# Second attention head's operands written in place from a direct load; the splitting of x moved among the last hidden tiles of the experts

## What was changed

The second head (index 1) is no longer loaded once, split and moved. It is loaded twice, on both halves of the partitions, into the space of the first weights (`second_raw`), and ScalarE and VectorE write its operands in place, as for the first head. Its projection, mask bits and mask rows come later in the plan (the plan's steps 3.67 to 4.89; before, they stood at about step 0 to 3). Head 3 takes the spare room that head 2 had; other entries of the plan move by up to three steps. At the last expert unit of each batch (7 and 15) ScalarE splits the next pass's x among the hidden tiles of pair 1 instead of among the next unit's weights, and GpSimd writes three of the seven low parts. The second weights are split in the order of the pairs, and at unit 16 GpSimd splits the first four hidden tiles between the two halves of the second weights; the first `second` of each pair waits for that pair's half alone. The diff, cut to its core:

```diff
...
-        "move_high": -7.69,
-        "move_low": -6.17,
-        "experts": [-4.78, -4.3, -0.67],
-        "first_head": [-0.05, -0.05, -1.68, -3.16, -2.49],
-        "second_head": [-1.9, -1.9, -1.9, -1.9, -2.03, -1.9, -1.9, -1.1, -1.27, -1.1, -2.27, -1.1],
-        "third_head": [-6.15, -3.61, -4.78, -6.21, -6.62, -3.53, -4.05, 0, 0, 0, 0, -0.25],
+        "low_qk": [-10.12, -9.58],
+        "move_high": -4.69,
+        "move_low": -4.09,
+        "experts": [-1.77, 2.45, 2.39],
+        "first_head": [-4.56, -4.46, -4.36, -4.26, -4.16],
+        "second_load": -5.44,
+        "second_high": [-3.78, -3.58, -3.09],
+        "second_low": [-4.42, -3.94, -3.84],
+        "second_head": [3.79, 4.19, 3.67, 4.49, 4.89],
+        "third_head": [-7.05, -4.41, -4.78, -4.91, -6.33, -4.38, -4.9, 0, 0, 0, 0, -0.25],
+        "fourth_head": [-12.75, -6.31, -6.58, -4.11, -5.43, -6.28, -6.8, 0, 0, 0, 0, 0],
...
-    X_LOW_ON_GPSIMD = (1, 3, 5)
+    X_LOW_ON_GPSIMD = ((1, 3, 5), (0, 1, 2), (0, 1, 2), ())
...
+    W2_ORDER = [pair + HK * n for pair in range(PAIRS) for n in range(MT // HK)]
+
+    def x_among_hidden(s):
+
+        return s + 1 in FIRST_OF_PASS and UNITS[s][0] == "expert"
...
+        second_raw = [w1_raw[:].rearrange("p t n -> p (t n)")[:, S * n:S * n + S] for n in range(2)]
...
+                elif stage == "second_load":
+
+                    for n, (src, loaded) in enumerate(((kT, second_k_loaded), (qT, second_q_loaded))):
+                        for rows in (TOP, BOTTOM):
+                            e.dma_start(second_raw[n][rows, :], src[1]).then_inc(loaded, 16)
...
-                if pair == 0 and g == 0:
-                    e.wait_ge(w2_low_done, MT * s + MT)
+                if g == 0:
+                    e.wait_ge(w2_low_done, MT * s + MT // HK * (pair + 1))
...
-                elif stage == "low_qk" and key[0] == 1:
-                    cols = columns(key[1])
-                    e.wait_ge(kq_high_done, 1)
-                    e.scalar_tensor_tensor(out=kq_raw[:, cols], in0=kq_raw[:, cols], scalar=kq_scale[:], in1=kq_hi[:, cols].bitcast(F32),
-                                           op0=ALU.mult, op1=ALU.subtract).then_inc(early_low, 1)
+                elif stage == "second_low":
+                    raw_k, raw_q = second_raw
+                    if key[0] == 0:
+                        e.wait_ge(second_k_loaded, 32)
+                        e.tensor_scalar(km_ops[:, 1, :], raw_k, SCALE, None, ALU.mult).then_inc(second_k_high, 1)
+                    elif key[0] == 1:
+                        e.wait_ge(second_k_high, 1)
+                        e.scalar_tensor_tensor(out=k_ops[TOP, 1, :], in0=raw_k[TOP], scalar=SCALE, in1=km_ops[TOP, 1, :].bitcast(F32),
+                                               op0=ALU.mult, op1=ALU.subtract).then_inc(second_k_low, 1)
+                    else:
+                        part = q_ops[BOTTOM, 1, :]
+                        e.wait_ge(second_q_high, 1)
+                        e.tensor_tensor(part, raw_q[BOTTOM], part.bitcast(F32), ALU.subtract).then_inc(second_q_low, 1)
...
-                        for k in range(FACTORS):
-                            if max(0, k - 1) == g:
+                        on_vector = [k for k in range(FACTORS) if k not in X_LOW_ON_GPSIMD[FIRST_OF_PASS[s + 1]]]
+                        for n, k in enumerate(on_vector):
+                            if max(0, n - 1) == g:
                                 low_x(FIRST_OF_PASS[s + 1], k)
...
+                elif stage == "second_high":
+                    raw_k, raw_q = second_raw
+                    if key[0] == 0:
+                        e.wait_ge(second_k_loaded, 32)
+                        e.activation(k_ops[BOTTOM, 1, :], raw_k[BOTTOM], ACT.Copy, scale=SCALE).then_inc(second_k_bottom, 1)
+                    elif key[0] == 1:
+                        e.wait_ge(second_q_loaded, 32)
+                        e.activation(q_ops[:, 1, :], raw_q, ACT.Copy).then_inc(second_q_high, 1)
+                    else:
+                        e.activation(qm_ops[TOP, 1, :], raw_q[TOP], ACT.Copy).then_inc(second_q_mask, 1)
...
+                        if m == 1 and x_among_hidden(s):
+                            for k in range(3):
+                                high_x(FIRST_OF_PASS[s + 1], k)
                         for n in range(4):
+                            if m == 1 and x_among_hidden(s):
+                                high_x(FIRST_OF_PASS[s + 1], 3 + n)
                             split_hidden(s, m, n)
...
-                        if s + 1 in FIRST_OF_PASS and i < FACTORS:
+                        if s + 1 in FIRST_OF_PASS and i < FACTORS and not x_among_hidden(s):
                             high_x(FIRST_OF_PASS[s + 1], i)
...
+            def early_low_x(r, k):
+                e.wait_ge(x_high_done, FACTORS * r + k + 1)
+                e.tensor_tensor(x_lo[:, k, :, :], b_raw(r, k), x_hi[:, k, :, :].bitcast(F32), ALU.subtract).then_inc(early_x_low, 1)
+
+            def low_second(s, n):
+                t = W2_ORDER[n]
+                e.wait_ge(w2_high_done, MT * s + n + 1)
                 e.tensor_tensor(w2_lo[:, t, :], w2_raw[:, t, :], w2_hi[:, t, :].bitcast(F32), ALU.subtract).then_inc(w2_low_done, 1)
...
                         low_weights(s, *divmod(i, FACTORS))
-                    for t in range(MT):
-                        low_second(s, t)
+
+                    first_hidden_first = s == EXPERT_UNITS
+                    for n in range(MT):
+                        if n == MT // HK and first_hidden_first:
+                            for i in range(4):
+                                low_g(s, 0, i)
+                        low_second(s, n)
                     for m in range(PAIRS):
                         for n in range(4):
-                            if kind == "ffn":
+                            if kind == "ffn" and not (m == 0 and first_hidden_first):
                                 low_g(s, m, n)
+                    if s + 1 in FIRST_OF_PASS:
+                        for k in X_LOW_ON_GPSIMD[FIRST_OF_PASS[s + 1]]:
+                            early_low_x(FIRST_OF_PASS[s + 1], k)
                 due = [divmod(i, FACTORS) for i in range(early_weights(s + 1))] if s + 1 < len(UNITS) else []
                 for i, factor in enumerate(due):
...
```

More of the change, by code:

```diff
@@ L56, in build @@
         "score": [0, 0, 0, 0, 0, 0],
[L57 to L60, removed]
+        "find_max": [0.36, 0.86, 0.48, 0.14, 0.43, 0.21],
+        "exponentiate": [1.33, 0.95, 1.21, 1.06, 1.21, 1.21],
+        "normalise": [4.46, 3.46, 4.03, 3.78, 3.47, 2.88],
+        "find_unmatched": [3.11, 3.49],
         "add_epsilon": [3.75, 3.61],
[L62 to L66, removed]
+        "invert": [4.32, 3.74],
+        "turn": [6.3, 6.17, 5.98, 6.3, 6.3, 5.98, 6.75, 6.17, 5.98],
+        "high_turned": [6.67, 6.78, 6.39, 6.71, 6.78, 6.44, 6.92, 6.51, 6.11],
+        "low_turned": [6.97, 7.22, 6.63, 6.97, 6.9, 6.79, 6.61, 6.9, 6.72],
+        "attend": [10.83, 11.42, 11.7, 10.79, 10.99, 12.13],
         "copy_lowpart": [12.24, 12.64],
-        "assemble": [12.66, 12.92],
-        "load_qk": -9.95,
+        "assemble": [12.53, 12.79],
+        "load_qk": -10.01,
         "scale_k": -10.19,
         "high_qk": -10.12,
-        "low_qk": [-10.12, -9.5],
-        "move_high": -7.69,
-        "move_low": -6.17,
-        "experts": [-4.78, -4.3, -0.67],
-        "first_head": [-0.05, -0.05, -1.68, -3.16, -2.49],
-        "second_head": [-1.9, -1.9, -1.9, -1.9, -2.03, -1.9, -1.9, -1.1, -1.27, -1.1, -2.27, -1.1],
-        "third_head": [-6.15, -3.61, -4.78, -6.21, -6.62, -3.53, -4.05, 0, 0, 0, 0, -0.25],
+        "low_qk": [-10.12, -9.58],
[9 more added lines that the diff above has]
+        "fourth_head": [-12.75, -6.31, -6.58, -4.11, -5.43, -6.28, -6.8, 0, 0, 0, 0, 0],
         "project": [-3.86, -2.74],
@@ L81, in build @@
         "mask_rows": -1.66,
-        "load_v": 2.36,
+        "load_v": 2.39,
         "high_v": 5.02,
[L84 to L89, removed]
+        "low_v": 5.43,
+        "load_first": [5.18, 8.69, 11.18, 13.8, 52.84, 53.39, 58.82, 59.98],
+        "sum_weights": [20.65, 25.3, 27.41, 31.34],
+        "split_weights": [26.54, 30.81, 31.49, 38.58, 40.36, 41.84, 47.0, 48.86, 50.86, 52.86, 54.86, 56.86, 58.86, 59.22],
+        "split_second": [71.1, 76.93, 85.04, 85.96],
+        "sum_x": [62.5, 68.65, 76.32, 79.34],
         "high_x": [97.24, 97.7, 97.99, 98.19, 98.39, 98.79, 99.05],
         "low_x": [97.24, 97.84, 98.04, 98.24, 98.44, 98.57, 99.04],
-        "product": [98, 98.85, 99, 99.5, 100.49, 100.5, 101.82, 105.2, 105.4, 105.6, 105.8, 106, 106.2, 106.4],
+        "product": [
+            98.28, 99.13, 99.28, 99.78, 100.77, 100.78, 102.1, 105.48, 105.68, 105.88, 106.08, 106.28, 106.48,
+            106.68,
+        ],
         "copy_first": [99.19, 105.68],
@@ L97, in build @@
         ],
-        "high_hidden": [104.2, 104.3, 104.4, 104.5, 106.4, 106.8, 107, 107.27],
```

(97 more changed lines are left out.)

## The computation

```python
# attention: 2 batches x 8 heads, 768 tokens, head size 64
q_bits, k_bits = (q @ proj > 0), (k @ proj > 0)        # 6 bits each
mask   = q_bucket[:, :, :, None] == k_bucket[:, :, None, :]   # equal bit patterns
scores = where(mask, q @ k.T / sqrt(64), -1e9)
attn   = softmax(scores) @ v                           # -> x [1536, 512]
# four experts, hidden size 1024, each token weighted by its domain probabilities p
x = sum(p[:, e:e+1] * (relu(x @ w1[e]) @ w2[e]) for e in range(4))
# feed-forward, hidden size 2048
h = x @ w_in
g = where(h >= 1, h, where(h <= -1, 0, (h + 1)**2 / 4))
return g @ w_out
```

## Baseline

| | before |
|---|---|
| time, median of 3 (range) | 1015.67 us (1015.54 to 1016.33) |
| the profiled execution: time, span | 1016.0 us, 1014.2 us |
| TensorE matmul (PE) busy | 985.9 us, 97% |
| GpSimd (POOL) busy | 750.5 us, 74% |
| VectorE (DVE) busy | 715.6 us, 71% |
| ScalarE (ACT) busy | 560.8 us, 55% |

### Its profile

One profiled execution on the slowest core, in us unless ns is written; L12 is line 12 of the kernel. 1 busy time (PEld: TensorE's weight loads), 2 busy tenths in 40 slices (PEclk: granted clock), 3 DMA queues, 4 the chain that ended last, 5 costly groups with the idle time before them and its releaser, 6 DMA issues.

```text
span 1014.2 us, 16742 instructions
## 1 busy us (share of the span) xinstructions
PE 985.9 (97%) x5600; PEld 946.7 (93%) x5600; DVE 715.6 (71%) x1191; ACT 560.8 (55%) x1266; POOL 750.5 (74%) x827
## 2 busy tenths in 40 slices
PE   4999999998999999999999999999998999999998
PEld 3998999998999999999999999999996998889987
DVE  5899999998665556657866555666685567875664
ACT  4899999997343333433524333243365555775553
POOL 3788899996247866679765787666979589897782
PEclk8899999999999999999999999999998999999999
DMA  8454555520422112221232211222112221122301
GB/s 193 126 140 123 128 144 140 138 52 1 146 84 83 42 43 84 84 84 35 63 133 84 84 45 39 83 85 83 44 41 84 83 84 37 48 84 84 119 27 63
DMA packets 41973, 85.35 MB, mean 84 GB/s; under 512 B 4384, under 2 KB 7072, under 8 KB 41888
## 3 DMA queue, kind: packets, MB, share of 16 engines
q1 hardware_dynamic: 41568, 83.89, 27.5%
q10 hardware_dynamic: 320, 0.39, 0.1%
HBM read 63.40 MB, written 3.17 MB: 66 GB/s over the span
## 4 chain that ended last, share of the span: by engine, by line
PE 79%; POOL 8%; DVE 5%; ACT 3%; issue 2%; SPq 1%; DMA 1%; ACTq 0%; POOLq 0%; DVEq 0%
PE psum L670 35%; PE psum L639 29%; PE psum L739 5%; PE psum L726 5%; POOL w_lo L1153 3%; PE psum L712 2%; PE psum L714 2%; DVE probsT_lo L947 2%; POOL w_lo L1173 1%; DVE row_negmax L938 1%; PE psum L693 1%; POOL x L1188 1%; POOL h_lo L1178 1%; ACT x_hi L1015 1%; DMA v_raw<-in_v 1%
## 5 line engine op out<-in xcount | busy, mean ns | idle before, releaser
L639 PE MATMUL psum<-x_hi,w_hi 128*128 128x384 f32 x672 | 225.5, 335 | 2.6 <-issue 1.9
L639 PE MATMUL psum<-x_hi,w_lo 128*128 128x384 f32 x672 | 224.7, 334 | 0.0
L639 PE MATMUL psum<-x_lo,w_hi 128*128 128x384 f32 x672 | 224.6, 334 | 0.0
L1153 POOL TENSOR_TENSOR w_lo<-w_sums,w_hi 128x256 fp32r<-128x256 f32 x192 | 150.9, 792 | 57.8 <-ACT w_hi L998 57.6
L1153 POOL TENSOR_TENSOR w_lo<-w_raw,w_hi 128x256 fp32r<-128x256 f32 x144 | 117.5, 816 | 100.2 <-ACT w_hi L998 100.1
L670 PE MATMUL psum<-h_hi,w_hi 128*128 128x384 f32 x512 | 171.1, 334 | 1.3 <-POOL w_lo L1173 1.3
L670 PE MATMUL psum<-h_lo,w_hi 128*128 128x384 f32 x512 | 171.0, 334 | 0.0
L670 PE MATMUL psum<-h_hi,w_lo 128*128 128x384 f32 x512 | 171.0, 334 | 0.0
L1019 ACT ACTIVATE a_b<-psum 128x384 f32<-128x384 f32 x48 | 23.4, 487 | 206.8 <-PE psum L639 206.8
L639 PEld LDWEIGHTS psum<-x_hi,w_hi 128*128 128x128 f32 x672 | 126.1, 188 | 5.9 <-issue 5.6
L1173 POOL TENSOR_TENSOR w_lo<-w_raw,w_hi 128x512 fp32r<-128x512 f32 x96 | 121.5, 1304 | 10.6 <-ACT w_hi L1005 10.6
(11 more groups left out here) (97 smaller groups left out, 2174.0 us busy)
## 6 DMA issues: line engine op xcount, KB each, us to landing
w_raw<-in_w SPq DMA_DIRECT2D x30, 1024.0 KB, 5.2
w_raw<-in_w_in SPq DMA_DIRECT2D x8, 1024.0 KB, 5.2
w_raw<-in_w_out SPq DMA_DIRECT2D x8, 1024.0 KB, 5.1
v_raw<-in_v SPq DMA_DIRECT2D x16, 192.0 KB, 2.4
gate<-gate_dram SPq DMA_DIRECT2D x2, 1536.0 KB, 6.7
out<-x SPq DMA_DIRECT2D x12, 256.0 KB, 4.2
kq_raw<-in_kT SPq DMA_DIRECT2D x14, 192.0 KB, 3.2
kq_raw<-in_qT SPq DMA_DIRECT2D x14, 192.0 KB, 3.5
```

What stands on the lines that cost most here:

```text
L639: done = e.matmul(psum[:, bank, 0:HALF], left, right, start=t == 0 and n == 0, stop=t == HK - 1 and n == 2)
L1153: e.tensor_tensor(w1_lo[:, m, k, :, :], a_raw(m, k), w1_hi[:, m, k, :, :].bitcast(F32), ALU.subtract).then_inc(w1_low_done, 1)
```

## Measured

New time over old: 0.9905, so faster.

| | before | after |
|---|---|---|
| time, median of 4 (range) | 1015.72 us (1015.54 to 1016.33) | 1006.35 us (1005.26 to 1006.91) |
| the profiled execution: time, span | 1016.0 us, 1014.2 us | 1005.26 us, 1003.5 us |
| PE busy | 985.9 us | 980.5 us |

The ratio is 0.9905, with a 95% interval of 0.9888 to 0.9923: 9.4 us less. The profiled execution of after is the fastest of its four, so the two traces differ by more than the medians, 10.7 us.

A forecast was written before the change was run, and what follows sets the result against it. TensorE was taken to bound the kernel nearly everywhere, gains coming only where it idles or its clock is low: 1015.7 − 7 (feed-forward start) − 2 (attention start) = 1006.7 us, range 1002.5 to 1012.5.

The forecast's parts named there:

- The total and the direction: Whole kernel: 1015.7 us was to fall to 1006.7 us; faster by over 0.2% with a chance of 0.88.
- The first feed-forward unit: Start of the feed-forward pass (unit 16): PE's 4.9 us wait and most of the clock's loss should go, about 7 us.
- ScalarE's 7 × 0.74 = 5.2 us of x parts: Feed-forward start: taken from ScalarE ahead of GpSimd's weights; with 2.5 us of second weights, 7.7 us against the 4.9 us wait.
- Unit 8, the second expert pass: Start of the second expert pass: no such wait stands in the rows, so nothing was counted.
- The clock: Around the feed-forward start: granted clock averages 0.89, costing about 2.8 us of 25.05 us of matmuls; most should go.
- The start of attention: Attention's first tiles: second head's split and projection leave the way of the first scores, 2 us gained.
- The way to a slower kernel: Attention and pass starts: late direct load, delayed last expert groups, 2 to 3 us each; some 1019 us; slower 0.06.

## Review

### Why the prediction was right, and which of its steps were not

The main cause of the 9.4 us is the order of the second weights at the starts of two passes, with the first hidden tiles of the feed-forward pass split between their halves. Put alone into the kernel before, it took 5.1 us off (1010.89 us, ratio 0.9953, 0.9938 to 0.9968). GpSimd splits two second weights instead of four (2.5 for 5.0 us) before TensorE can go on. At the first feed-forward unit TensorE's wait fell with it from 4.9 to 2.5 us, and the half clock behind the wait did not come: the same 72 matmuls took 16.60 us, before 19.52 us. The second cause is the start of attention, 2.6 us by the kernel with only that part (1013.41 us, ratio 0.9971, 0.9962 to 0.9981). The two add up to 7.7 us; both together, without the move of x, took 8.9 us off (1007.12 us, ratio 0.9915, 0.9899 to 0.9932). The rest up to 9.4 us is within the intervals and is not shown to belong to any part.

**The total and the direction** were right: 1006.7 us was forecast, 1006.35 us measured. That TensorE gains where it waits and where its clock is low was right too. That the sum fits to 0.4 us is luck: one term was too large, one was left out, one was too small.

**The first feed-forward unit, forecast at 7 us, gave 5.5 us in the traces.** The failed step was to add ScalarE's 7 × 0.74 = 5.2 us of x parts to the 2.5 us of the reordered weights, and to conclude that the wait of 4.9 us goes. It fell by 2.6 us, about what the reordered weights alone take out of the chain. With x put back among the weights the wait was 2.5 us, with x moved 2.3 us: those 5.2 us were worth 0.2. (x moved with the second weights in their old order was not run.) They stand in the chain of waits, but behind them GpSimd has work of its own and must wait for the last expert groups. Once x is out of the way, the first group comes no earlier. The three x parts on GpSimd run beside VectorE's sums of the next weights, and the first two sums take 3.40 us. First VectorE in the kernel with the change, then in the one with x back; the columns are start, duration, engine, line:

```profile
732.58 3.40 DVE L832 TENSOR_TENSOR w_sums<-w_raw 128x512 f32<-128x512 f32 x2
```

```profile
733.96 1.28 DVE L832 TENSOR_TENSOR w_sums<-w_raw 128x512 f32<-128x512 f32 x2
```

GpSimd's additions are in turn shorter where VectorE has less of x to split beside them. GpSimd with the change, then with x back:

```profile
740.69 1.66 POOL L1259 TENSOR_TENSOR x<-x,gated_tmp 128x384 f32<-128x384 f32 x1 [1.36 <-DVE gated_tmp L917]
...
743.73 1.01 POOL L1259 TENSOR_TENSOR x<-x,gated_tmp 128x384 f32<-128x384 f32 x1
```

```profile
740.50 1.66 POOL L1259 TENSOR_TENSOR x<-x,gated_tmp 128x384 f32<-128x384 f32 x1 [1.36 <-DVE gated_tmp L917]
...
743.54 1.72 POOL L1259 TENSOR_TENSOR x<-x,gated_tmp 128x384 f32<-128x384 f32 x1
```

By this point the kernel with the change is 1.8 us ahead in its matmuls (5.2 against 3.4 us), yet its first addition starts 0.2 us later, 1.9 to 2.0 us lost, and the shorter operations give 2.1 us back. What slows them is argued from such pairs of rows and was not tried by itself. The Trainium skill, page SBUF — State Buffer, section Who interferes with whom, says that a VectorE instruction with two SBUF inputs contends with a GpSimd instruction that reads SBUF. The rows agree: an addition took 1.66 to 1.74 us beside VectorE's x parts and 1.01 us without them.

**Unit 8, the second expert pass, was counted as nothing** because "no such wait stands in the rows". A smaller wait of 1.3 us for the low second weights did stand in the waits of the kernel before. With the order alone it went, and 1.6 us were gained there. This is the term that was left out, and it about made up for the one that was too large.

**The clock.** That the half clock would go with the wait was right as to the outcome: behind 4.9 us of waiting it fell, behind 2.3 and 2.5 us it did not, in the profiled executions. Its size was right as well: 2.8 us were put down to it, 2.9 us came back. (At another place the clock fell behind 2.2 us; see the last section.)

**The start of attention, forecast at 2 us, gave 2.6 us.** The reason given, that the second head's split and projection leave the way of the first scores, is half of it. The waits read for it, 3.1 us for the mask rows and 2.5 us for exponentials, were set beside 3.5 us of idle from 12.6 to 34.5 us, but the wait for the mask rows ends at 12.63 us and so lies ahead of that stretch. With the second head's projection and mask rows placed later but the old load kept, the third tile came 3.8 us early and the kernel was no faster (1016.7 us, ratio 1.0006). All of it was lost again to v, which landed at 23.9 us behind twelve moves and held ScalarE for 4.5 us. With v issued first as well, and no direct load at all, the kernel took 1011.43 us (0.9953, 0.9939 to 0.9968), at least as good a start as the direct load's; with v first and the places as before, 1015.74 us (0.9991, 0.9981 to 1.0001). The prediction did not see v: it read the waits, which name ScalarE, and not what ScalarE waited for.

**The way to a slower kernel** was that the direct load lands late and holds the first head's mask bits, while x among the hidden tiles delays the last expert groups by 2 to 3 us. It did not come, but half of it is in the rows: x did cost the last expert groups ahead of the first feed-forward pass 1.9 to 2.0 us, which the shorter additions gave back (above). The direct load reached VectorE at 9.0 us, after a wait of 0.8 us; the first head's mask bits did move from 8.42 to 9.61 us behind it, but the mask rows, which release the first score, came earlier, 10.68 for 12.02 us.

### What to carry to other kernels

An engine's work in the chain is worth its duration only as long as the next engine in the chain has nothing else to wait for: follow the same instructions in both traces, shifted by the lead so far, before its duration is counted. What an in-order engine waits for next, once the first wait is gone, is the second half of any gain; here a load queued behind transfers swallowed a lead of 3.8 us whole. When a consumer needs its inputs in a known order, produce them in that order and wait for each part alone: here this added no instruction to any engine, and GpSimd's busy time stayed (751.5 us with the order alone, 750.5 us before).

### What the runs showed that was not expected

The new plan of attention has lengthened one wait of PE at the end of attention, 2.2 us for 1.5 us. That wait in the kernel before, to be read against `PE psum L677 <- issue: 2.5, 2, 2.2` after:

```profile
PE psum L639 <- issue: 1.9, 2, 1.5
```

"issue" means that the profile shows nothing the engine waited for. In two of the kernels that have it the clock was half for a while behind it, in the profiled execution of the changed kernel not. The stretch from 243 to 252 us (length, PE busy, granted clock), first in the kernel with x put back among the weights (it was much the same with only the part on attention), then in the changed kernel:

```profile
243.00:252.00 9.00, 7.26 (x37) 0.81 0.00 0
```

```profile
243.00:252.00 9.00, 7.36 (x47) 1.00 0.00 0
```

It costs 1.9 us: matmul by matmul, that kernel's lead over before fell there from 3.8 to 1.9 us. The two slower runs of the changed kernel, 1006.83 and 1006.91 us, have a mean clock of 0.998, the two faster ones 1.0; whether it is this stretch, no trace of them shows.

The granted clock is 1.00 in all of 12.6 to 34.5 us after, but the matmuls say otherwise up to 22 us. PE's pairs of the kernel after, start and duration:

```profile
18.18 0.84 PE L759 MATMUL psum<-km_ops,qm_ops 76*128 76x384 f32 x2
...
22.97 0.51 PE L759 MATMUL psum<-km_ops,qm_ops 76*128 76x384 f32 x2
```

A trace without a record of a lower clock is no proof of the full one; at the start of a span, the durations decide.
